# A delta-rule kernel on TensorE: first and last level of a triangular inverse with 64 columns a head

### What is the reference?

```python
def _attn_ref(q, k, v, beta):
    k_n = k / (np.linalg.norm(k, axis=-1, keepdims=True) + 1e-06)
    state = np.zeros((B, H, D, D)); y = np.zeros_like(q)
    for t in range(S):
        kt, vt, bt = (k_n[:, :, t], v[:, :, t], beta[:, :, t, None])
        y[:, :, t] = np.einsum('bhd,bhde->bhe', q[:, :, t], state)
        v_old = np.einsum('bhde,bhd->bhe', state, kt)
        state = state + bt[:, :, :, None] * np.einsum('bhd,bhe->bhde', kt, vt - v_old)
    return y

def _moe_ref(x, w_gate, w_val, w_out, rms_g):      # d_ff 1536
    xn = x / np.sqrt(np.mean(x * x, axis=-1, keepdims=True) + 1e-06) * rms_g
    g = xn @ w_gate
    return (g / (1.0 + np.exp(-g)) * (xn @ w_val)) @ w_out

def _moe2_ref(x, w_in, w_out):                     # d_ff 2048
    h = x @ w_in
    return (h * np.tanh(np.log1p(np.exp(h)))) @ w_out
```

### What was edited?

Level 1 and level 7 become one step each, with the 64 columns a head that change. At level 1 VectorE fills the odd columns of `Tm` from the identity and adds the identity to the even ones. At level 7 the result goes into the odd columns of `Tt` itself, so the buffer `TtR` is gone; GpSimd's writing of `Tt` then waits for the last reader of the unit two before. The order of the steps is written anew with 23 in place of 25. For the last unit GpSimd leaves out a subtraction that nothing reads.

```diff
-              (FIRST_AHEAD, "P1a"), (SECOND_AHEAD, "Z5"), (FIRST_AHEAD, "P1b"), (SECOND_AHEAD, "P6"), (FIRST_AHEAD, "P2"),
-              (SECOND_AHEAD, "T6"), (FIRST_AHEAD, "T2"), (SECOND_AHEAD, "Z6"), (FIRST_AHEAD, "Z2"), (SECOND_AHEAD, "P7"),
-              (FIRST_AHEAD, "P3"), (SECOND_AHEAD, "Z7a"), (FIRST_AHEAD, "T3"), (SECOND_AHEAD, "Z7b"), (FIRST_AHEAD, "Z3")]
+              (SECOND_AHEAD, "Z5"), (FIRST_AHEAD, "P1"), (SECOND_AHEAD, "P6"), (FIRST_AHEAD, "P2"), (SECOND_AHEAD, "T6"),
+              (FIRST_AHEAD, "T2"), (SECOND_AHEAD, "Z6"), (FIRST_AHEAD, "Z2"), (SECOND_AHEAD, "P7"), (FIRST_AHEAD, "P3"),
+              (SECOND_AHEAD, "Z7"), (FIRST_AHEAD, "T3"), (FIRST_AHEAD, "Z3")]
...
                 if step == "GA3":                                       # GpSimd
                     pool.wait_ge(s_pm, pm(u, "1b"))
+                    if u.back(2).exists():
+                        pool.wait_ge(s_cmm, cmm(u.back(2), "TR"))
...
-                elif level < LEVELS:                                    # ScalarE
+                else:
                     dst, src = columns(Tt[:, u.par, :, :], level, 1), half_columns(src, level)
-                else:
-                    half = "ab".index(step[2])
-                    if u.back(2).exists():
-                        act.wait_ge(s_cmm, cmm(u.back(2), "TR"))
-                    dst, src = TtR[:, u.par, half * HH:(half + 1) * HH, :], src.rearrange("p (h t) -> p h t", h=HH)
...
                 if level == 1:                                          # VectorE
-                    half = "ab".index(step[2])
-                    hs = slice(half * HH, (half + 1) * HH)
-                    nc.vector.tensor_tensor(Tm[:, u.par, hs, :], src.rearrange("p (h t) -> p h t", h=HH),
-                                            ident[:, :].unsqueeze(1).to_broadcast([P, HH, P]), ALU.add).then_inc(s_iev, 1)
-                else:
-                    dst = columns(Pm[:, level - 2, :, :], level, 0)
-                    eye = columns(ident[:, :], level, 0).unsqueeze(1).to_broadcast(list(dst.shape))
-                    nc.vector.tensor_tensor(dst, half_columns(src, level), eye, ALU.add).then_inc(s_iev, 1)
+                    odd = columns(Tm[:, u.par, :, :], 1, 1)
+                    nc.vector.tensor_copy(odd, columns(ident16, 1, 1).unsqueeze(1).to_broadcast(list(odd.shape)))
+                dst = columns(Tm[:, u.par, :, :] if level == 1 else Pm[:, level - 2, :, :], level, 0)
+                eye = columns(ident[:, :], level, 0).unsqueeze(1).to_broadcast(list(dst.shape))
+                nc.vector.tensor_tensor(dst, half_columns(src, level), eye, ALU.add).then_inc(s_iev, 1)
...
                     if level == 1:                                      # TensorE
-                        half = "ab".index(step[2])
-                        for h in range(half * HH, (half + 1) * HH):
-                            mm = nc.tensor.matmul(dst[:, h % HH * P:(h % HH + 1) * P], Noff[:, u.par, 1, h, :], ident16, start=True, stop=True)
+                        for h in range(H):
+                            mm = nc.tensor.matmul(dst[:, h * P // 2:(h + 1) * P // 2], Noff[:, u.par, 1, h, :],
+                                                  columns(ident16, 1, 0)[:, :, 0], start=True, stop=True)
...
-                    for h in range(half * HH, (half + 1) * HH):         # Z7a, Z7b; Z7 now runs with the other levels
-                        mm = nc.tensor.matmul(dst[:, h % HH * P:(h % HH + 1) * P], Pm[:, level - 2, h, :], Tt[:, u.par, h, :],
-                                              start=True, stop=True)
```

More of the change, by code:

```diff
@@ L95, in inversion_steps @@
 def inversion_steps():
-    steps = ["KT", "GA0", "GA1", "GA2", "GA3", "P1a", "P1b"]
+    steps = ["KT", "GA0", "GA1", "GA2", "GA3", "P1"]
     for level in range(2, LEVELS):
         steps += [f"{kind}{level}" for kind in "PTZ"]
-    return steps + [f"P{LEVELS}", f"Z{LEVELS}a", f"Z{LEVELS}b"]
+    return steps + [f"P{LEVELS}", f"Z{LEVELS}"]
 INV = inversion_steps()
@@ L140 @@
 MASKED = 5
-MASKS_AFTER = {"GA1": ["1a"], "GA3": ["1b", "2"], "P1b": ["3"]}
+MASKS_AFTER = {"GA1": ["1a"], "GA3": ["1b", "2"], "P1": ["3"]}
 MASKS_AFTER.update({f"P{level - 2}": [f"{level}"] for level in range(4, MASKED + 1)})
@@ L224, in build @@
         Pm = sb(a, "Pm", [P, LEVELS - 1, H, P], F16)
-        TtR = sb(a, "TtR", [P, 2, H, P], F16)
         Z = sb(a, "Z", [P, H, D], F32)
@@ L260, in build @@
         ot = sb(b, "ot", [P, KT, TILE], F32)
-        gap = sb(b, "gap", [P, 2120], F32)
+        gap = sb(b, "gap", [P, 1096], F32)
         w2o_hi = sb(b, "w2o_hi", [P, F2, DM], F32R)
@@ L628, in masked @@
                 else:
-                    pool.wait_ge(s_imm, imm(u, "P1b" if level == 3 else f"P{level - 2}"))
+                    pool.wait_ge(s_imm, imm(u, "P1" if level == 3 else f"P{level - 2}"))
                     if level == 3:
@@ L658, in xT @@
             def xT(step, u):
+                if u.c == UNITS - 1:
+                    return
                 pool.wait_ge(s_Shi, u.count(1, 1))
@@ L690, in copies @@
                 src = xbank(u, step)[:, :]
-                if step == "P1a":
+                if step == "P1":
                     act.wait_ge(s_pkc, u.count(1, 1))
@@ L1119, in inv @@
                 elif step[0] == "P":
-                    if level <= MASKED:
+                    if 1 < level <= MASKED:
                         pe.wait_ge(s_pm, pm(u, step[1:]))
-                    if level == 2:
-                        out += [(u, "P1a"), (u, "P1b")]
-                    elif level > 2:
+                    if level == 1:
+                        pe.wait_ge(s_pm, pm(u, "1b"))
+                    elif level == 2:
+                        out.append((u, "P1"))
+                    else:
                         out.append((u, f"T{level - 1}"))
@@ L1135, in inv @@
                                                   columns(Tm[:, u.par, h, :], level, 0), start=True, stop=True)
-                elif level < LEVELS:
+                else:
                     out.append((u, f"P{level}"))
@@ L1176, in chain @@
                 elif step == "U1":
-                    wait_inv_out(pe, (u, f"Z{LEVELS}a"), (u, f"Z{LEVELS}b"))
+                    wait_inv_out(pe, (u, f"Z{LEVELS}"))
                     pe.wait_ge(s_ca, ca(u, "Zr"))
                     for h in range(H):
-                        mm = nc.tensor.matmul(psC[:, D * h:D * (h + 1)], TtR[:, p, h, :], Zr[:, h, :], start=True, stop=True)
+                        mm = nc.tensor.matmul(psC[:, D * h:D * (h + 1)], Tt[:, p, h, :], Zr[:, h, :], start=True, stop=True)
                 elif step == "NU":
@@ L1188, in chain @@
                     for h in range(H):
-                        mm = nc.tensor.matmul(psC[:, D * h:D * (h + 1)], TtR[:, p, h, :], Res[:, h, :], start=True, stop=True)
+                        mm = nc.tensor.matmul(psC[:, D * h:D * (h + 1)], Tt[:, p, h, :], Res[:, h, :], start=True, stop=True)
                 elif step == "Y":
```

### What did one profiled run look like?

The page is one execution under the profiler, slowest core; times in us unless marked ns, Lnnn a source line. Parts: engine busy times, 40 slices in busy tenths (PEclk is TensorE's granted clock), DMA queues, the critical chain, the costliest instruction groups (busy, mean ns, idle before and its releaser), DMA issues.

```text
span 1177.8 us, 36404 instructions
## 1 busy us (share of the span) xinstructions
PE 1112.7 (94%) x15969; PEld 1000.8 (85%) x15969; DVE 621.0 (53%) x1045; ACT 631.1 (54%) x1217; POOL 459.4 (39%) x316
## 2 busy tenths in 40 slices
PE   2567999999999999999999999999999999999998
PEld 1245899999999999999999999988888888888886
DVE  5888677777776677777766763443121212212111
ACT  4456666676677777777776665453332323232222
POOL 2657666666666666666666650000000000000000
PEclk9978999999999999999999999999999999999999
DMA  4321011111111111111111000430100000010000
GB/s 132 95 70 53 16 30 30 30 30 30 30 30 37 36 34 37 31 30 30 30 30 30 16 16 9 176 115 1 54 1 27 27 27 27 1 55 1 27 1 27
DMA packets 40332, 44.47 MB, mean 38 GB/s; under 512 B 6000, under 2 KB 34288, under 8 KB 39792
## 3 DMA queue, kind: packets, MB, share of 16 engines
q1 hardware_dynamic: 40176, 42.15, 11.9%
HBM read 32.70 MB, written 9.44 MB: 36 GB/s over the span
## 4 chain that ended last, share of the span: by engine, by line
PE 89%; DVE 4%; POOL 2%; ACT 2%; issue 2%; DMA 1%; SPq 0%; ACTq 0%; DVEq 0%; POOLq 0%
PE bank L1234 24%; PE bank L1272 17%; PE bank L1287 17%; PE bank L1247 12%; PE bank L1111 3%; PE bank L1134 3%; PE bank L1150 2%; PE bank L1148 2%; PE bank L1175 1%; PE bank L1198 1%; PE bank L1194 1%; PE bank L1205 1%; POOL Noff L633 1%; PE bank L1091 1%; PE bank L1157 1%
## 5 line engine op out<-in xcount | busy, mean ns | idle before, releaser
L633 POOL TENSOR_TENSOR Noff<-NA_hi,const 128x512 f16<-128x512 f16 (+1 forms) x144 | 267.8, 1874 | 234.0 <-ACT NA_hi L686 233.0
L1047 DVE TENSOR_TENSOR g_lo<-gg,g_hi 128x512 fp32r<-128x512 f32 x96 | 66.5, 693 | 281.2 <-ACT gg L843 281.0
L840 ACT ACTIVATE g_hi<-bank 128x512 fp32r<-128x512 f32 x96 | 57.4, 598 | 258.3 <-PE bank L1272 258.3
L1234 PE MATMUL bank<-xT_hi,wg_hi 128*128 128x128 f16 x864 | 159.7, 220 | 0.7 <-DVE xT_lo L978 0.7
L1234 PE MATMUL bank<-xT_hi,wv_hi 128*128 128x128 f16 x864 | 156.8, 219 | 3.4 <-DVE hid_lo L995 3.4
L1247 PE MATMUL bank<-hid_hi,wo_hi 128*128 128x128 f16 x864 | 158.4, 219 | 1.2 <-DVE hid_lo L995 1.2
L1234 PE MATMUL bank<-xT_lo,wg_hi 128*128 128x128 f16 x864 | 159.6, 220 | 0.0
L1234 PE MATMUL bank<-xT_hi,wg_lo 128*128 128x128 f16 x864 | 159.5, 220 | 0.0
L1247 PE MATMUL bank<-hid_lo,wo_hi 128*128 128x128 f16 x864 | 158.1, 219 | 0.0
L1247 PE MATMUL bank<-hid_hi,wo_lo 128*128 128x128 f16 x864 | 158.0, 219 | 0.0
L1234 PE MATMUL bank<-xT_lo,wv_hi 128*128 128x128 f16 x864 | 156.5, 219 | 0.0
(11 more groups left out here) (151 smaller groups left out, 3172.5 us busy)
## 6 DMA issues: line engine op xcount, KB each, us to landing
stage<-w_out SPq DMA_DIRECT2D x7, 768.0 KB, 4.8
k_raw<-k_tok SPq DMA_DIRECT2D x24, 192.0 KB, 2.4
q_raw<-q_col SPq DMA_DIRECT2D x48, 96.0 KB, 2.5
v_raw<-v_tok SPq DMA_DIRECT2D x24, 192.0 KB, 2.9
x_col<-x2T SPq DMA_DIRECT2D x24, 192.0 KB, 2.1
xt_lo<-x_col SPq DMA_DIRECT2D x6, 768.0 KB, 5.0
out_col<-ot SPq DMA_DIRECT2D x6, 768.0 KB, 3.5
stage<-w_in SPq DMA_DIRECT2D x3, 1024.0 KB, 5.5
```

Source lines behind the costliest of these rows:

```text
L633: nc.gpsimd.tensor_tensor(Noff[:, u.par, level % 2, hs, :], NA_hi[:, u.tri, hs, 0, :], mask, ALU.mult).then_inc(s_pm, 1)
L840: nc.scalar.activation(g_hi[:, x.f % 4, :], HB[x.f % 4][:, :], ACT.Mish).then_inc(s_ghi, 1)
L1047: nc.vector.tensor_tensor(g_lo[:, x.f % 4, :], gg[:, x.f % 2, :], g_hi[:, x.f % 4, :].bitcast(F32), ALU.subtract).then_inc(s_glo, 1)
L1234: mm = nc.tensor.matmul(out[:, m * P:(m + 1) * P], w[:, k, f * P:(f + 1) * P], x[:, u.par, k, :], start=(k == 0 and i == 0), stop=(k == KT ...
```

### How long did it take before?

| what | value |
|---|---|
| time, median of 3 runs | 1179.05 us (1178.95 to 1179.24) |
| profiled execution: time, span | 1179.68 us, 1177.8 us |
| mean granted clock of TensorE | 0.986 |
| PE busy | 1112.7 us, 94% of the span |
| PEld busy | 1000.8 us, 85% |
| DVE busy | 621.0 us, 53% |
| ACT busy | 631.1 us, 54% |
| POOL busy | 459.4 us, 39% |
| PE's part of the chain that ended last | 89% |

### Did it help?

The edit cost 3.1% of the run time.

The changed kernel takes 1215.22 us (1214.45 to 1215.62) against 1179.1 us: a ratio of 1.031, interval 1.029 to 1.032, so 36 us slower.

The account below looks back on a forecast made before the run. TensorE's own stream was taken to set the time: two narrowed steps save 0.42 us a unit, over 22 counted units 9.2 us off 1179.1 us, giving 1170 us, range 1167 to 1175.

Parts of the forecast that it names:

- one premise: Stretch from 200 to 400 us: TensorE, busy for all 200.00 us, sets the time; a matmul taken out comes off the end.
- Removing 0.42 us of TensorE's work a unit gains 9 us.: Levels 1 and 7 on TensorE: each step falls from 0.44 to 0.23 us; 22 units counted, 9.2 us saved.
- More room between the steps.: Behind level 1: steps lie wider apart, so VectorE's copy and addition end some 0.3 us ahead of level 2.
- The new waits: Named as the risk: level 1 needs both masked halves, done by about 406.4 us; level 2 waits for copy and addition.
- The copy at 0.6 us: VectorE's copy of 512 elements behind level 1: estimated at 0.6 us, with 0.69 us for the addition after it.
- The prediction's way to the other side: Stride-two copy over 1.5 us, TensorE waits 0.7 us or more a unit, about 1186 us; slower by over 0.2%: 0.06.
- VectorE and GpSimd at 144 and 132 of 200 us: Stretch from 200 to 400 us: VectorE busy 143.59 us and GpSimd 132.26, against TensorE's 200.00.

### Why was the prediction wrong?

The main cause of the 36 us is the new order of the steps: 23 places in a slot in place of 25, where a slot is the stretch of the schedule for one unit of 128 tokens. With the order of the changed kernel alone, its wide steps kept and no copy, the kernel before took 1214.6 us, as much as the changed one (1215.2); its slot rose from 28.31 to 29.90 us, for 30.10 in the changed kernel.

The forecast was 1170 us, from one premise: TensorE was busy for 200.00 of 200.00 us, so a matmul taken out of its stream comes off the end. That step failed. The period of a slot was set by a loop in which TensorE is only one part: from the state product (KS) 7.92 us of TensorE's fixed order to the Gram step (GA2, products of keys for a later unit), 3.23 us over VectorE and ScalarE until GpSimd can mask its result, 16.91 us of GpSimd without a gap up to `S_lo` (the low part of the state), and 0.26 us until KS of the next slot, which reads it: 28.32 us, where the slot was 28.31. TensorE's own work filled that period but for about 0.1 us, so two limits stood side by side and the busy time showed only one.

- **Removing 0.42 us of TensorE's work a unit gains 9 us.** The premise was wrong; the size fits. Neither narrowed step stands between KS and GA2, TensorE's part of the loop. With the narrow steps at their old places in the slot and the new copy left out, the kernel took 1179.3 us against 1178.1 us of the kernel before beside it: nothing gained, and TensorE idle some 0.5 us ahead of KS. With one GpSimd operation of 1.16 us also moved behind `S_lo`, the same steps gave 1165.9 us and a slot of 27.80 us, 0.51 less than before: 0.42 of the steps and the 0.1 that TensorE had waited. That split is argued from these sizes, as no run moved the operation in the kernel before. Both of these kernels lack columns that the copy fills and later steps read, so neither computes the inverse; no run of the narrow steps shows a gain with the copy in place.
- **More room between the steps.** That fewer steps lie wider apart was counted only as room for the copy. The wider grid also moves GA2 later. KS to GA2 grew by 1.01 us, and VectorE's product with `sil`, a step of the first network, fell between the two halves of the eviction of GA2, which held GpSimd's start back by another 0.59 us. The third part, 0.19 us, is GpSimd's writing of `Tt`, slowed beside the copy. The three make 1.79 us a slot. From the third KS on, nineteen of them make 34 us; the third KS itself comes 2 us later than before, and the stretch behind the last of the nineteen is 1 us shorter.
- **The new waits** were looked for where the diff had edited a wait: level 1, which needs both masked halves, and level 2 behind the copy. The masks were in time and the in-place `Tt` didn't hold GpSimd up. The wait that cost the time was that of KS for `S_lo`, which the diff doesn't touch.
- **The copy at 0.6 us** was mis-sized: it took 1.07 us in the changed kernel and 1.87 us with the steps at their old places. In the changed kernel leaving it out gave only 3 us (1211.8), as the loop hid most of it. At the old places it is what TensorE waits for, 1.09 us a slot: 1194.3 us with it, 1179.3 without. The prediction's way to the other side, a copy of over 1.5 us that holds TensorE up by 0.7 us or more in each unit (1186 us), is thus a real wait, but not the one that set the changed kernel's time.
- **VectorE and GpSimd at 144 and 132 of 200 us** were read as slack. GpSimd's idle time lay ahead of its two masks of level 1 alone, where it waits for ScalarE's `NA_hi` (the result of GA0 and of GA2); behind the second of them it had none until `S_lo` was done.

### What carries over to other kernels?

An engine that is busy all the time may share its period with a loop through engines that aren't: take one point of the steady slot, follow what each start waits for until it comes back to the same point of the next slot, and compare the sum with the slot. If they agree, work taken out beside the loop brings nothing, and what moves a member of the loop later costs its shift in every slot (here 1.01 and 0.59 us). Where places in a schedule are fractions of the number of steps, taking steps out moves all the others; hold them in place, and test the order by itself.

### What did the runs show of the hardware?

A wait of TensorE of about 0.1 us leaves no trace in its busy time: a 128-column matmul is drawn 0.22 us long while the next starts 0.055 us after it, so a start 0.16 us later still falls inside the bar. The gap between starts shows it, and so does the constant 0.26 us from the releaser's end.

VectorE's copy (SBUF to SBUF, 512 elements) ended 0.31 us after the end of the GpSimd operation that was running when it began, wherever it stood: in the changed kernel at 398.49 after 398.18 (a mask of 2.13 us begun at 396.05), and with the steps at their old places at 417.86 after 417.55 (`Tt`). The other copies of both kernels end 0.31 or 0.32 us behind such an end as well. If nothing of the copy is done before it, 0.76 of the 1.07 us and 1.56 of the 1.87 us are waiting. The GpSimd operation behind it is longer in turn: the `Tt` begun at 398.13 took 2.32 us, for 2.13 without the copy. The Trainium skill, "SBUF — State Buffer", section "SBUF: two separate sides", states that GpSimd and those VectorE operations that use both of VectorE's ports (a mode for single-input copies, among others) share a pair of SBUF ports, which the one that starts first holds for its whole instruction while the other is blocked. Both traces agree with that in the times; that the copy ran in this mode isn't shown by them.
